# State's products in four quarters of TensorE, and one visit per job, in a kernel of linear attention and two feed-forward layers

## The chip, the cores and the metric

The kernel runs on one core of a Trainium2 chip. The metric is the device time of one execution in microseconds (us). Lower is better. The median over several runs is quoted, and one further execution was profiled.

## The reference

Attention with a decaying state over 768 steps, for 4 batches and 8 heads of 48 features, and behind it two feed-forward layers on the 3,072 tokens:

```python
for t in range(S):
    state = alpha[:, :, t, :, None] * state + np.einsum('bhd,bhe->bhde', k[:, :, t], v[:, :, t])
    y[:, :, t] = np.einsum('bhd,bhde->bhe', q[:, :, t], state)
# x: y with its heads side by side, (3072, 384)
h = x @ w_in                      # (384, 2048)
x = np.maximum(0.01 * h, h) @ w_out
h = x @ w2_in
out = np.where(h > 0.0, h, np.exp(np.minimum(h, 0.0)) - 1.0) @ w2_out
```

## The kernel before

**The feed-forward.** Tokens are taken in units of 256 (two chunks of 128) and blocks of one or two units: 7 blocks in the first layer, 6 in the second. Each block runs over 16 steps of 128 hidden features; a step of a block is a slot, and there are 208 slots. In a slot TensorE runs `first_product(slot + 2)`, nine wide products into `h_ps[slot % 2]`, and `second_product(slot)`, nine more into the three banks `o_ps`. Nine, since each factor is split into a high and a low float32r part (hi*hi, lo*hi, hi*lo) for three tiles. A wide product has 256 columns in the first two blocks (slots 0 to 31) and 512 behind them. Between them ScalarE makes `g` and `g_hi` from `h_ps` (L567, L579), and VectorE makes `g_lo` (L783).

**The attention.** Its work is cut into 24 jobs: job `d` is the unit `d // 2` and two of the four pairs of heads. In a job four groups `i = u * 2 + c` (pair `u`, chunk `c`) stand side by side, and each chunk falls into two halves of 64 steps. The head `0` of a pair lies on partitions 0 to 47, head `1` on 64 to 111, so that products of 48 or 64 rows and columns use one 64 by 64 quarter of TensorE's array each. The steps of a job, by engine:
- VectorE: `scan_decay` (L655), `chain_decays`, `invert` in two parts (L678, a reciprocal each) and `scale` (L684 to L688), which fold the decays into q and k.
- TensorE: `score` (L862, 16 products into the banks `s_ps`) and, in the same function, four transposes of the keys (L869) into `a_ps`. ScalarE copies them to `k_turned` (L539).
- TensorE: `update_states` (L895, 16 products of turned keys and values).
- VectorE: `mask_scores` (L707) and `carry_state` (L735 to L740), a chain of five or six short steps that reads the updates and writes `state_in` and `state`. Each step waits for the one before it.
- TensorE: `attend`. Its inner function `see` multiplies q with the state (L915) in two batches, between which TensorE waits for the semaphore `crossed`, since the two row groups change banks there. Then come the products with the scores (L938).
- ScalarE copies the result (L549, L550), SP moves it into `x_raw` for the feed-forward, and `split_x` on VectorE (L760, L763) makes `x_hi` and `x_lo`. The first product of a block waits for it.

**The order of the work.** Every engine runs its own list in program order, and semaphores are all that ties them. `JOB_SLOT` gives each job from 2 on its slot: 3, 8, 12, 16, 20 and 24 for jobs 2 to 7, then every fourth slot (27, 31, 35 and so on, to 87 for job 23). At `JOB_SLOT[d]` TensorE runs `attend(d - 1)` (from job 8 on; the earlier jobs attend three slots behind their own) and `score(d)`, at `JOB_SLOT[d] + 2` it runs `update_states(d)`, each time ahead of that slot's wide products. Jobs 0 and 1 and some warm-up products stand ahead of slot 0; this part is called the head.

## Time and profile before

| | |
|---|---|
| median of 3 runs | 906.87 us (906.5 to 907.27) |
| the profiled execution | 908.53 us |
| its span in the trace | 906.8 us |
| TensorE (PE) busy | 893.7 us, 99% |
| VectorE (DVE) busy | 498.8 us, 55% |
| ScalarE (ACT) busy | 294.3 us, 32% |
| GpSimd (POOL) busy | 64.9 us, 7% |
| mean granted clock of TensorE | 0.992 |

Times in the rows are counted from the start of the span. PE is TensorE's products, PEld its weight loads. A row of a timeline gives start and duration in us, the engine, the line of the kernel, the operation, its output and inputs, and how many records were merged ("x32"); what follows in brackets is idle time of the engine ahead of it and what ended it ("issue" is nothing that the profile shows). The duration runs from the first start to the last end, and consecutive products overlap, so the pace is read from starts. A product of plain float32 (the small ones of the attention) appears as two records, a wide one as one.

### The profile page before, as it was taken

To read this page: it belongs to the slowest core of one execution; us is meant where nothing else is said; L and a number is where in the kernel's file an instruction comes from. 1 tells how busy PE (TensorE), PEld (TensorE's weight loads), DVE (VectorE), ACT (ScalarE), POOL (GpSimd) and SP (SyncE) were. 2 spreads that over 40 slices of the span, in tenths; PEclk is the share of its full clock that TensorE was granted. 3 is DMA by queue.
4 is the path that set the end of the run, shared out by engine and by line. 5 is a ranking of instruction groups with operands and counts; after the bars stand their busy time and mean duration, and the time that the engine had idled before them with its cause. 6 is when DMAs were issued, how large, how long until landed. Compare 5 with 4: busy or idle time off the path is not lost.

```text
span 906.8 us, 16755 instructions
## 1 busy us (share of the span) xinstructions
PE 893.7 (99%) x6826; PEld 745.2 (82%) x6826; DVE 498.8 (55%) x915; ACT 294.3 (32%) x557; POOL 64.9 (7%) x64
## 2 busy tenths in 40 slices
PE   7999999999999999999999999999999999999998
PEld 5899988888888888888888888888888888888886
DVE  7898876666655556652222465445455454455443
ACT  2353332223223222322334432323322322322322
POOL 7230000000000000000035410000000000000000
PEclk8899999999999999999999999999999999999999
DMA  8745423222112331200023300200200200200101
GB/s 222 187 140 179 97 57 102 56 49 84 49 49 56 95 79 50 84 10 19 19 87 105 126 15 1 70 1 1 70 1 0 70 1 1 70 0 1 35 1 35
DMA packets 50715, 53.85 MB, mean 59 GB/s; under 512 B 8784, under 2 KB 44368, under 8 KB 50640
## 3 DMA queue, kind: packets, MB, share of 16 engines
q1 hardware_dynamic: 47680, 39.72, 15.9%
q0 software_dynamic: 2304, 12.58, 4.2%
q8 instruction: 54, 0.88, 0.4%
q10 hardware_dynamic: 656, 0.49, 0.2%
q14 instruction: 21, 0.17, 0.1%
HBM read 38.62 MB, written 9.44 MB: 53 GB/s over the span
## 4 chain that ended last, share of the span: by engine, by line
PE 96%; DVE 3%; issue 1%; DMA 0%; POOL 0%; DVEq 0%; ACT 0%; POOLq 0%
PE h_ps L959 15%; PE h_ps L961 14%; PE h_ps L960 14%; PE o_ps L976 14%; PE o_ps L975 14%; PE o_ps L974 14%; PE s_ps L915 3%; PE s_ps L895 1%; PE s_ps L862 1%; PE a_ps L869 1%; PE s_ps L938 1%; DVE q_k_decay L678 1%; DVE state_in L735 0%; DMA q_k_decay<-qkd 0%; DVE x_lo L763 0%
## 5 line engine op out<-in xcount | busy, mean ns | idle before, releaser
L783 DVE TENSOR_TENSOR g_lo<-g,g_hi 128x512 fp32r<-128x512 f32 (+1 forms) x208 | 135.4, 651 | 226.0 <-ACT g_hi L579 87.5
L959 PE MATMUL h_ps<-x_hi,w_hi 128*128 128x512 f32 (+1 forms) x624 | 238.2, 382 | 2.1 <-DVE x_lo L763 1.6
L961 PE MATMUL h_ps<-x_hi,w_lo 128*128 128x512 f32 (+1 forms) x624 | 232.8, 373 | 0.0
L960 PE MATMUL h_ps<-x_lo,w_hi 128*128 128x512 f32 (+1 forms) x624 | 232.6, 373 | 0.0
L974 PE MATMUL o_ps<-g_hi,w_hi 128*128 128x512 f32 (+1 forms) x624 | 232.6, 373 | 0.0
L975 PE MATMUL o_ps<-g_lo,w_hi 128*128 128x512 f32 (+1 forms) x624 | 232.5, 373 | 0.0
L976 PE MATMUL o_ps<-g_hi,w_lo 128*128 128x512 f32 (+1 forms) x624 | 232.4, 372 | 0.0
L567 ACT ACTIVATE g<-h_ps 128x512 f32<-128x512 f32 (+1 forms) x112 | 60.2, 537 | 248.6 <-PE h_ps L961 248.6
L959 PEld LDWEIGHTS h_ps<-x_hi,w_hi 128*128 128x128 f32 x624 | 117.3, 188 | 24.6 <-DVE x_lo L763 2.1
L961 PEld LDWEIGHTS h_ps<-x_hi,w_lo 128*128 128x128 f32 x624 | 117.4, 188 | 21.0
L975 PEld LDWEIGHTS o_ps<-g_lo,w_hi 128*128 128x128 f32 x624 | 117.5, 188 | 20.8
L974 PEld LDWEIGHTS o_ps<-g_hi,w_hi 128*128 128x128 f32 x624 | 117.5, 188 | 20.6
L976 PEld LDWEIGHTS o_ps<-g_hi,w_lo 128*128 128x128 f32 x624 | 117.5, 188 | 20.5
L960 PEld LDWEIGHTS h_ps<-x_lo,w_hi 128*128 128x128 f32 x624 | 117.5, 188 | 19.6
L770 DVE TENSOR_SCALAR part<-part 128x512 f32<-128x512 f32 x96 | 44.9, 468 | 115.7 <-ACT part L572 115.7
L572 ACT ACTIVATE part<-h_ps 128x512 f32<-128x512 f32 x96 | 57.4, 598 | 142.8 <-PE h_ps L961 142.8
L583 ACT CAST g_hi<-g 128x512 fp32r<-128x512 f32 x96 | 59.5, 620 | 118.4 <-DVE g L775 118.4
L678 DVE RECIPROCAL q_k_decay<-running 112x260 f32<-112x260 f32 x48 | 84.9, 1771 | 0.8
L484 POOL TENSOR_TENSOR w_lo<-w_raw,w_hi 128x768 fp32r<-128x768 f32 x24 | 46.0, 1920 | 437.1 <-ACT w_hi L559 420.4
L775 DVE TENSOR_TENSOR g<-h_ps,part 128x512 f32<-128x512 f32 x96 | 66.4, 692 | 3.3
L579 ACT ACTIVATE g_hi<-h_ps 128x512 fp32r<-128x512 f32 (+1 forms) x112 | 59.5, 532 | 0.0
L915 PEld LDWEIGHTS s_ps<-q_k_decay,state_in 48*64 48x64 f32 (+1 forms) x680 | 25.3, 129 | 13.6 <-issue 8.2
(81 smaller groups left out, 471.4 us busy)
## 6 DMA issues: line engine op xcount, KB each, us to landing
w_raw<-w_layers POOLq DMA_DIRECT2D x16, 768.0 KB, 5.1
q_k_decay<-qkd SPq DMA_DIRECT2D x32, 224.0 KB, 4.1
x_raw<-x_mid SPq DMA_DIRECT2D x6, 768.0 KB, 6.0
x_mid<-y_out SPq DMA_DIRECT2D x5, 768.0 KB, 4.3
q_k_decay<-qkd SPq DMA_DIRECT2D x16, 227.5 KB, 3.1
q_k_decay<-qkd SPq DMA_DIRECT2D x32, 112.0 KB, 2.8
x_raw<-y_pair SPq DMA_DIRECT2D x69, 48.0 KB, 2.0
v_t<-v_pairs SPq DMA_DIRECT2D x16, 192.0 KB, 4.6
```

The costliest lines, as they stand in the source:

```text
L567: nc.scalar.activation(g[:, s, 0:n], h_ps[s][:, 0:n], ACT.Prelu, alpha=SLOPE).then_inc(g_ready, 1)
L579: nc.scalar.activation(g_hi[:, j % G_SLOTS, 0:n], h_ps[s][:, 0:n], ACT.Prelu, alpha=SLOPE).then_inc(g_hi_ready, 1)
L583: nc.scalar.copy(g_hi[:, j % G_SLOTS, 0:n], g[:, s, 0:n]).then_inc(g_hi_ready, 1)
L678: nc.vector.reciprocal(decay_of(d)[:, part_of], running[:, d % 2, part_of]).then_inc(inverted, 1)
L775: nc.vector.tensor_tensor(g[:, s, 0:n], h_ps[s][:, 0:n], part[:, s, 0:n], ALU.max).then_inc(g_ready, 1)
L783: nc.vector.tensor_tensor(g_lo[:, j % G_SLOTS, 0:n], g[:, s, 0:n], g_hi[:, j % G_SLOTS, 0:n].bitcast(F32), ALU.subtract).then_inc(g_lo_rea ...
L959: mm(ps, w_hi[:, m, cols], x_hi[:, blk % 2, k, 0:n], start=(k == 0), stop=False)
L960: mm(ps, w_hi[:, m, cols], x_lo[:, blk % 2, k, 0:n], start=False, stop=False)
L961: last = mm(ps, w_lo[:, m, cols], x_hi[:, blk % 2, k, 0:n], start=False, stop=(k == KT - 1))
L974: mm(ps, w_hi[:, m, cols], g_hi[:, s, 0:n], start=(m == 0), stop=False)
L975: mm(ps, w_hi[:, m, cols], g_lo[:, s, 0:n], start=False, stop=False)
L976: last = mm(ps, w_lo[:, m, cols], g_hi[:, s, 0:n], start=False, stop=(m == STEPS - 1))
```

## The change

1. `attend` sorts its results by pair instead of by head: the output partitions of a product now follow `u` (the pair), the columns follow head and chunk. `see` issues both `u` of a chunk in a row. The results' rearrangement (`y_half`, `pieces`, `moves`) follows.
2. For jobs from 8 on (`LONE_JOBS`), `update_states(d)` is called inside `attend(d - 1)`, between the two batches with the state, and writes into `a_ps` and `h_ps[1]`. VectorE's `carry_state(d)` moves from slot `JOB_SLOT[d] + 2` to `JOB_SLOT[d]`.
3. At these slots the second product comes first, then TensorE waits for `state_steps`, then comes the first product, which writes the bank of the updates.
4. The turning of the keys is a function of its own, `turn_keys`, and runs one slot earlier for these jobs; VectorE's `scan_decay`, `invert` and `scale` follow one slot earlier, and `split_x` moves ahead of them in a slot (behind `scale`).
5. In the head `update_states(1)` comes ahead of `attend(0)`, ten warm-up products stand behind both `attend`s (before: one between and seven behind), `invert(2, 1)` comes ahead of the splits and `scale(2)` goes to slot 1. At the first unit of a batch `carry_state` takes six steps that read the updates earlier, in place of five. GpSimd's subtractions of the weight steps 2 and 3 wait for the scan of job 2.

```diff
     for d, slot in JOB_SLOT.items():
-        near = d >= 2 + len(EARLY_SLOTS) and d + 1 in JOB_SLOT
+        near = d >= 1 + len(EARLY_SLOTS) and d + 1 in JOB_SLOT
-    STATES_AT = {slot + 2: d for slot, d in SLOT_JOB.items()}
+    LONE_JOBS = FIRST_JOBS + len(EARLY_SLOTS)
+    STATES_AT = {slot + (2 if d < LONE_JOBS else 0): d for slot, d in SLOT_JOB.items()}
+    def turned_at(d):
+        return JOB_SLOT[d] - (1 if d >= LONE_JOBS else 0)
+    TURN_AT = {turned_at(d): d for d in JOB_SLOT}
+    READY_SLOT = {turned_at(d) - 1: d for d in JOB_SLOT}
...
         def update_banks(d):
+            if d >= LONE_JOBS:
+                return a_ps, h_ps[JOB_SLOT[d] % 2]
...
-                        if not layer and m < EARLY_LOWS - 1:
-                            pool.wait_ge(decays_joined, joined_after(FIRST_JOBS - 1))
-                        elif not layer and m == EARLY_LOWS - 1:
-                            pool.wait_ge(decays_joined, joined_after(2))
+                        if not layer and m < EARLY_LOWS:
+                            if m < 2:
+                                pool.wait_ge(decays_joined, joined_after(FIRST_JOBS - 1))
+                            else:
+                                pool.wait_ge(scanned, FIRST_JOBS + 1)
...
             def carry_state(d):
+                if s == 0:
+                    stepped(nc.vector.tensor_copy(seen(0, 1), updates_of(d, 0)[:, :, 0]))
+                    stepped(nc.vector.tensor_tensor(now, updates_of(d, 0)[:, :, 0], decayed(1), ALU.mult))
+                    for u in range(2):
+                        stepped(nc.vector.scalar_tensor_tensor(
+                            seen(1, 0)[:, u], updates_of(d, 1)[:, u, 0], kept[:, u, 1:2], now[:, u], ALU.mult, ALU.add))
...
             def attend(d):
-                def see(i, half, head):
+                def place_of(u, c, half, head, n):
+                    at = HQ + (head * UNIT + c) * HALF
+                    return banks(d)[half][u * ROW_B:u * ROW_B + n, at:at + HALF]
+                def see(c, half, head):
+                    for u in range(2):
+                        n = DH if u else ROW_B
+                        rows = slice(head * ROW_B, head * ROW_B + DH)
+                        at = (u * UNIT + c) * P + half * HALF
+                        found = mm(place_of(u, c, half, head, n), state_in[rows, half, u, c, 0:n], qt[rows, at:at + HALF],
+                                   start=(half, u) not in begun, stop=False, skip_group_check=True)
-                for i in range(GROUPS):
-                    see(i, 0, 1)
-                    last = see(i, 1, 0)
+                for c in range(UNIT):
+                    see(c, 0, 1)
+                    last = see(c, 1, 0)
                 last.then_inc(crossed, 1)
+                if attends_with_next(d) and d + 1 >= LONE_JOBS:
+                    update_states(d + 1)
                 pe.wait_ge(crossed, d + 1)
...
             for slot in range(SLOTS):
+                d = SLOT_JOB.get(slot, 0)
                 if slot in ATTEND_AT:
                     attend(ATTEND_AT[slot])
                 if slot in SLOT_JOB:
-                    score(SLOT_JOB[slot])
-                if slot in STATES_AT:
+                    score(d)
+                if slot in TURN_AT:
+                    turn_keys(TURN_AT[slot])
+                if STATES_AT.get(slot, LONE_JOBS) < LONE_JOBS:
                     update_states(STATES_AT[slot])
-                if slot + LAG < SLOTS:
+                if d >= LONE_JOBS:
+                    second_product(slot)
+                    pe.wait_ge(state_steps, steps_after(d))
                     first_product(slot + LAG)
-                second_product(slot)
+                else:
+                    if slot + LAG < SLOTS:
+                        first_product(slot + LAG)
+                    second_product(slot)
```

Three places in the programs' order follow. L915, L938, L862 and L895 of before are L951, L977, L883 and L923 of the changed kernel; L959 and L974 are L997 and L1012.

TensorE at slot 31, around `crossed` in `attend(8)`, before:

```order
L915 MATMUL s_ps0<-q_k_decay,state_in 48x64
L915 MATMUL s_ps1<-q_k_decay,state_in 64x64
L915 MATMUL s_ps0<-q_k_decay,state_in 48x64
L915 MATMUL s_ps1<-q_k_decay,state_in 64x64
L915 MATMUL s_ps0<-q_k_decay,state_in 64x64 [waits crossed]
L915 MATMUL s_ps1<-q_k_decay,state_in 48x64
L915 MATMUL s_ps0<-q_k_decay,state_in 64x64
L915 MATMUL s_ps1<-q_k_decay,state_in 48x64
```

The same place now, from the third product of the first batch on; L923 is `update_states(9)`:

```order
L951 MATMUL s_ps1<-q_k_decay,state_in 64x64
L951 MATMUL s_ps1<-q_k_decay,state_in 48x64
L951 MATMUL s_ps0<-q_k_decay,state_in 64x64
L951 MATMUL s_ps0<-q_k_decay,state_in 48x64
L951 MATMUL s_ps1<-q_k_decay,state_in 64x64
L951 MATMUL s_ps1<-q_k_decay,state_in 48x64
L923 MATMUL a_ps<-v_t,k_turned 64x48 [waits g_hi_ready,v_loaded0,turn_copied]
L923 MATMUL a_ps<-v_t,k_turned 48x48
L923 MATMUL h_ps1<-v_t,k_turned 64x48
L923 MATMUL h_ps1<-v_t,k_turned 48x48
```

The heads (the two shapes, by output partitions) took turns with the banks before; now both shapes go to a bank in a row, and behind the first batch follow the updates and not the wait for `crossed`.

TensorE at the end of the same visit, from the last product of `score(9)` on, before:

```order
L862 MATMUL s_ps1<-q_k_decay 64x64
L869 MATMUL a_ps<-ident,q_k_decay 128x112 [waits turn_copied]
L869 MATMUL a_ps<-ident,q_k_decay 128x112 x3
L959 MATMUL h_ps1<-x_hi,w_hi 128x512 [waits g_hi_ready]
L960 MATMUL h_ps1<-x_lo,w_hi 128x512
L961 MATMUL h_ps1<-x_hi,w_lo 128x512
L959 MATMUL h_ps1<-x_hi,w_hi 128x512
L960 MATMUL h_ps1<-x_lo,w_hi 128x512
L961 MATMUL h_ps1<-x_hi,w_lo 128x512
L959 MATMUL h_ps1<-x_hi,w_hi 128x512
L960 MATMUL h_ps1<-x_lo,w_hi 128x512
L961 MATMUL h_ps1<-x_hi,w_lo 128x512
```

And now:

```order
L883 MATMUL s_ps1<-q_k_decay 64x64
L1012 MATMUL o_ps0<-g_hi,w_hi 128x256 [waits g_lo_ready,g_hi_ready]
L1013 MATMUL o_ps0<-g_lo,w_hi 128x256
L1014 MATMUL o_ps0<-g_hi,w_lo 128x256
L1012 MATMUL o_ps1<-g_hi,w_hi 128x256
L1013 MATMUL o_ps1<-g_lo,w_hi 128x256
L1014 MATMUL o_ps1<-g_hi,w_lo 128x256
L1012 MATMUL o_ps2<-g_hi,w_hi 128x256
L1013 MATMUL o_ps2<-g_lo,w_hi 128x256
L1014 MATMUL o_ps2<-g_hi,w_lo 128x256
L997 MATMUL h_ps1<-x_hi,w_hi 128x512 [waits g_hi_ready,state_steps]
L998 MATMUL h_ps1<-x_lo,w_hi 128x512
```

The four transposes have left this place (they stand ahead of slot 30's wide products), the second product has moved ahead of the first, and the first now waits for `state_steps`.

VectorE from the `g_lo` of slot 28 on (made in slot 27), before:

```order
L783 TENSOR_TENSOR g_lo<-g,g_hi 128x256
L655 SCALAR_TENSOR_TENSOR running<-q_k_decay,restart 112x520
L667 TENSOR_TENSOR chunk_decay<-running 112x2
L670 TENSOR_TENSOR chunk_decay<-end_decay,running 112x2
L673 COPY end_decay<-running 112x2
L707 COPY_PREDICATED scores<-causal,s_ps 128x256 x2
L783 TENSOR_TENSOR g_lo<-g,g_hi 128x256
L678 RECIPROCAL q_k_decay<-running 112x260
L783 TENSOR_TENSOR g_lo<-g,g_hi 128x256
L735 TENSOR_TENSOR state_in<-state,chunk_decay 112x2x48
L736 TENSOR_TENSOR state_in<-state_in,s_ps 112x2x48
L740 TENSOR_TENSOR state<-state_in,s_ps 112x96
```

And now, from the same `g_lo` on:

```order
L804 TENSOR_TENSOR g_lo<-g,g_hi 128x256
L755 TENSOR_TENSOR state_in<-state,chunk_decay 112x2x48
L756 TENSOR_TENSOR state_in<-state_in,a_ps 112x2x48
L757 TENSOR_TENSOR state<-state_in,h_ps 112x96
L758 TENSOR_TENSOR state_in<-state,chunk_decay 112x2x48
L759 TENSOR_TENSOR state_in<-state_in,a_ps 112x2x48
L761 TENSOR_TENSOR state<-state_in,h_ps 112x96
L692 RECIPROCAL q_k_decay<-running 112x260
L721 COPY_PREDICATED scores<-causal,s_ps 128x256 x2
L804 TENSOR_TENSOR g_lo<-g,g_hi 128x256
L692 RECIPROCAL q_k_decay<-running 112x260
L804 TENSOR_TENSOR g_lo<-g,g_hi 128x256
```

The six state steps of job 8 stood behind two `g_lo` and a reciprocal, and now stand right behind the first `g_lo`; the scan of job 9 has moved ahead of these rows.

## Rows read from the trace of the kernel before

**Rows 1.** The page: the chain that ended last, shares of the span by engine

```profile
PE 96%; DVE 3%; issue 1%; DMA 0%; POOL 0%; DVEq 0%; ACT 0%; POOLq 0%
```


**Rows 2.** Timeline of TensorE around the visit at 308 (start, duration, line, instruction)

```profile
307.48 0.39 PE L975 MATMUL o_ps<-g_lo,w_hi 128*128 128x512 f32 x1
307.70 0.39 PE L976 MATMUL o_ps<-g_hi,w_lo 128*128 128x512 f32 x1
...
309.70 0.65 PE L862 MATMUL s_ps<-q_k_decay 48*64 48x64 f32 x30
310.28 0.60 PE L869 MATMUL a_ps<-ident,q_k_decay 112*128 112x112 f32 x4
310.65 0.47 PE L959 MATMUL h_ps<-x_hi,w_hi 128*128 128x512 f32 x1
...
311.19 0.39 PE L961 MATMUL h_ps<-x_hi,w_lo 128*128 128x512 f32 x1
```


**Rows 3.** Timeline of TensorE's weight loads in the same visit

```profile
308.02 0.55 PEld L915 LDWEIGHTS s_ps<-q_k_decay,state_in 48*48 48x48 f32 x16 [0.35 <-issue]
308.76 0.54 PEld L915 LDWEIGHTS s_ps<-q_k_decay,state_in 48*64 48x64 f32 x16 [0.20 <-PE s_ps L915]
309.16 0.57 PEld L938 LDWEIGHTS s_ps<-part,v_t 64*48 64x48 f32 x32
```


**Rows 4.** Timeline of TensorE around the visit at 319

```profile
318.70 0.39 PE L976 MATMUL o_ps<-g_hi,w_lo 128*128 128x512 f32 x1
319.01 0.68 PE L895 MATMUL s_ps<-v_t,k_turned 64*64 64x48 f32 x32
319.62 0.50 PE L959 MATMUL h_ps<-x_hi,w_hi 128*128 128x512 f32 x1
319.95 0.39 PE L960 MATMUL h_ps<-x_lo,w_hi 128*128 128x512 f32 x1
```


**Rows 5.** Timeline of VectorE between the two visits

```profile
305.12 0.42 DVE L688 TENSOR_TENSOR q_k_decay<-q_k_decay 112x256 f32<-112x256 f32 x1
307.26 0.69 DVE L783 TENSOR_TENSOR g_lo<-g,g_hi 128x512 fp32r<-128x512 f32 x1 [1.73 <-ACT g L567]
...
319.76 0.26 DVE L738 COPY state_in<-s_ps 112x96 f32<-112x96 f32 x1 [0.81 <-PE s_ps L895]
```


**Rows 6.** VectorE and TensorE before slot 32; busy PE, PEld, DVE, ACT, POOL, 40 to 126

```profile
122.35 0.26 DVE L735 TENSOR_TENSOR state_in<-state,chunk_decay 112x96 f32<-112x96 f32 x1 [0.54 <-PE s_ps L895]
...
124.08 1.78 DVE L678 RECIPROCAL q_k_decay<-running 112x260 f32<-112x260 f32 x1
...
126.52 0.50 PE L959 MATMUL h_ps<-x_hi,w_hi 128*128 128x512 f32 x1 [1.20 <-DVE x_lo L763]
...
40.00:126.00 86.00, 84.47 (x1322) 79.25 (x1320) 76.34 (x163) 33.37 (x87) 10.05 (x9) 1.00 0.50 140
```


**Rows 7.** The head: timelines of TensorE, of VectorE and of GpSimd

```profile
18.30 1.91 PE L915 MATMUL s_ps<-q_k_decay,state_in 48*64 48x64 f32 x21 [2.38 <-DVE state_in L736]
...
26.34 4.32 PE L984 MATMUL h_ps<-restart 112*112 112x256 f32 x14
31.01 0.36 PE L959 MATMUL h_ps<-x_hi,w_hi 128*128 128x256 f32 x1 [0.35 <-DVE x_lo L763]
...
14.38 0.25 DVE L740 TENSOR_TENSOR state<-state_in,h_ps 112x96 f32<-112x96 f32 x1
14.67 3.20 DVE L735 TENSOR_TENSOR state_in<-state,chunk_decay 112x96 f32<-112x96 f32 x1
...
28.95 1.92 DVE L763 TENSOR_TENSOR x_lo<-x_raw,x_hi 128x256 fp32r<-128x256 f32 x1
...
14.17 3.58 POOL L484 TENSOR_TENSOR w_lo<-w_raw,w_hi 128x768 fp32r<-128x768 f32 x2
```


**Rows 8.** Stretches of the head: TensorE's busy us (records), granted clock, DMA share, GB/s

```profile
15.00:28.40 13.40, 10.71 (x155) 0.50 0.49 126
28.60:40.00 11.40, 10.94 (x80) 1.00 0.92 219
```

More of the change, by code:

```diff
@@ L330, in steps_after @@
         def steps_after(d):
-            return sum((5, 6, 5)[place(e)[1]] for e in range(d + 1))
+            return sum((6, 6, 5)[place(e)[1]] for e in range(d + 1))
         def moves(d):
@@ L923, in attend @@
-                for i in range(GROUPS):
-                    see(i, 0, 1)
-                    last = see(i, 1, 0)
+                    for u in range(2):
[4 more added lines that the diff above has]
+                                   start=(half, u) not in begun, stop=False, skip_group_check=True)
+                        begun.add((half, u))
@@ new lines, in attend @@
+                for head in range(2):
+                    for c in range(UNIT):
+                        for half in range(2):
+                            tokens = slice(half * HALF, (half + 1) * HALF)
+                            for u in range(2):
+                                i = u * UNIT + c
+                                n = ROW_B if u == 0 and not sees_state(d, c, half) else DH
+                                at = (2 * i + head) * DH
+                                last = mm(place_of(u, c, half, head, n), v_t[tokens, d % NB, at:at + n],
+                                          scores_of(d, head)[tokens, i * HALF:(i + 1) * HALF],
+                                          start=False, stop=True, skip_group_check=True)
@@ L989, in _ @@
             score(0)
+            turn_keys(0)
             update_states(0)
             score(1)
+            turn_keys(1)
+            update_states(1)
             attend(0)
-            update_states(1)
-            warm_up(1)
             attend(1)
-            warm_up(7)
+            warm_up(10)
             for j in range(LAG):
```

86 lines of the change are left out of this document (38 added, 48 removed).

## The prediction

> **What bounds the kernel now.** I read the chain that ended last first [rows 1]: 96% of it is TensorE's, 3% VectorE's. So the questions are what TensorE spends outside its 3,744 wide products, and where it stands still.
>
> A wide product of 512 columns starts 0.227 us after the one before it (307.48 and 307.70 in [rows 2]). The timeline of TensorE shows what interrupts that pace. In the steady part (jobs 8 to 23, four slots apart) each job costs two interruptions. The first holds the previous job's `attend`, then `score` and the turning of the keys: from the wide product at 307.70 to the next at 310.65 are 2.95 us, 2.72 more than the pace, and 0.09 more are lost until 311.19. I call it the long visit, 2.81 us [rows 2]. The second, two slots later, is `update_states` alone: 0.92 us from 318.70 to 319.62, that is 0.69 over the pace, with 0.13 behind it (0.10 of that until 319.95), so 0.82 us [rows 4]. Together 3.63 us a job, 58 us for 16 jobs.
>
> The weight loads split the long visit [rows 3]. The small products stand twice in the trace, so 16 of them are 32 records. `attend`'s products with the state (L915) go in two batches of 16 records; the rows last 0.55 and 0.54 us, less one load of 0.12 that is 27 ns a record. Its products with the scores (L938) load 32 records in 0.57 us, 14 ns a record, and `score` (L862) takes 0.65 less 0.22 us for 30, also 14 [rows 2, 3]. Between the two state batches lies a wait of 0.20 us (`crossed`).
>
> VectorE bounds nothing in the steady part, but it is nearly full at the beginning: 76.3 of 86 us from 40 to 126 us [rows 6]. There TensorE waits 1.20 us at 126.52 for `x_lo`, at the end of a chain of state steps, reciprocal and split [rows 6].
>
> **State's products in four quarters.** L915 now alternates two column groups within one row group and the two row groups between them, as L938 and L862 already do; before, a batch used two of the four 64 by 64 quarters. If it then runs at 14 ns a record, a batch of 16 takes 0.22 us in place of 0.43 [rows 3]: two batches, -0.42 us. The nearest rows for the other bound are L915's own, 27 ns, no gain. I take 14, since L938 has the same shapes and the same order of quarters. What the Trainium skill says against it, in TensorE: Matmul & The Clock Gate, section "Wait — 56ns, not 53.3ns?": the spacing from start to start of matmuls never falls below some 25 ns. By that page the state's products would stay where they are, and the sum would end at 896. The rows of L938 and L862 are already at 14 ns a record, against the rule.
>
> **One visit per job.** Per job from 8 on:
> - The short visit goes: -0.82. Its 32 records come into the long one: 0.68 less the last one's 0.22 is +0.46 [rows 4].
> - They stand between the two state batches, where TensorE waited 0.20 us. They last longer than that wait, so it should be gone: -0.20 [rows 3]; bound 0 if the semaphore is asked too late.
> - The four transposes leave the visit: from 310.28 to 310.65, -0.37 [rows 2]. Alone among wide products they cost at least that; above it, the 0.13 that follows an interruption [rows 4]. I take +0.45.
> - The quarters: -0.42.
>
> That is -0.90 a job, -14.4 us for 16 jobs. The bounds are -0.27 (no quarters, the wait stays) and -0.98.
>
> **The added wait.** Behind the visit the second product now comes first, and then TensorE waits until VectorE has done the state's steps, because the updates lie in the bank that the next first product writes. Everything on TensorE is queued behind that wait. The price from rows: `score` begins at 309.70 [rows 2], and the last products of `attend` end 0.2 later, at 309.9. VectorE starts 0.07 us after what it waits for (319.69 to 319.76, [rows 4, 5]) and six steps take 1.73 us (122.35 to 124.08, [rows 6]); with 0.1 for the way back TensorE may go on 1.9 us after `attend`. On TensorE `score` lasts until 310.35, wide products start 0.07 before such an end (319.62 against 319.69), and nine of them take 2.04 and 0.13 us: 2.55 us after `attend`. So 0.65 us are left where slots are 512 wide, and the wait costs nothing. At slots 27 and 31 the second product has 256 columns, 0.12 us each: 1.2 in place of 2.17 us, 1.6 us after `attend`, a stall of 0.3 each, +0.6 us. VectorE must be free: the `g_lo` that stands ahead of the steps ends at 307.95, 1.9 us before `attend` does [rows 5], and the scan of the next decays, which stood behind it, now lies one slot earlier. VectorE may thus be 2.6 us late before a steady visit stalls.
>
> Turning the keys a slot earlier needs scaled keys a slot earlier. They are made after the `g_lo` of two slots before the visit; scaling takes four operations of 0.42 us [rows 5], and more than a slot of wide products (4.1 us) lies between, so I cost it at nothing. Without that cover it would be up to 1.7 us a job. ScalarE copies the turned keys one slot earlier in the same 0.5 us, and SP's loads are asked for two jobs ahead as before: nothing.
>
> **The early part.** Jobs 2 to 6 and job 23 attend in visits of their own, 6 times -0.42 is -2.5 us.
>
> **The head** (until the first wide product at 31.01, [rows 7]). Now `update_states(1)` follows `turn_keys(1)` at once, and both `attend`s come behind. Before, `attend(0)` waited until 18.30 for the state. On VectorE the third state step (L735, both operands in SBUF) lasted from 14.67 to 17.87, 3.20 us in place of 0.26, while GpSimd subtracted weights (14.17 to 17.75); the step just ahead of it, which reads PSUM (L740, 14.38), took 0.25 in the same time. In the new form every step before the second `seen` reads PSUM, so I expect 0.25 each. The new order of times: keys of job 1 turned at 15.9 as now, copied by 16.5, updates 1.1 us at the low clock (twice 0.46 and the tail, [rows 4]), so 17.6; `attend(0)` and then `attend(1)` about 2.0 us each at the low clock, since the state batches halve. Both are done at 21.9, where the warm-up behind `attend(1)` now starts at 26.3. Behind it on VectorE: a copy, then two reciprocals (3.4 us) where one stood, to 25.7, and the first split by 26.4; its 1.92 us at 28.95 should become 0.4, since GpSimd's subtraction of the next weights will be over by then. On TensorE ten warm-up products follow from 21.6. Seven took 4.3 us, the first part at half clock: the granted clock is 0.50 from 15 to 28.4 us (the lower of the two levels, 1.2 GHz) and 1.00 after [rows 8]; it rose 2 us after the warm-up had begun. Ten then end at 27.3 or so. So the first wide product comes at 27.3 in place of 31.0: -3.7 us. Bounds: -4.4 (x is ready at 26.6) and -0.9 (the clock stays low until 28.5 and the warm-up ends at 30.1).
>
> **Between the head and slot 32** VectorE's work is the same, reordered. From the state steps of job 8 to the split for slot 32 VectorE now has about 9.3 us of work (steps 1.7, two reciprocals 3.4 and scaling 1.4 from [rows 5, 6], mask, two `g_lo` and the split some 2.8), TensorE from the end of that `attend` 7.7 us (`score` 0.7 with its change, 1.2, five half slots of 256 columns at 1.08, the turn 0.45); the stall at 126.52 stays and grows. TensorE comes earlier by the quarters, VectorE only as far as its idle time shrinks. I add +1.0; bounds 0 and +3.5 (all savings before slot 32 except the head's).
>
> **Sum.** -14.4 + 0.6 - 2.5 - 3.7 + 1.0 = -19.0 us. The profiled execution took 908.53 us (span 906.8 and 1.7 around it), so 889.5; the median of the runs is 1.66 below it, so **887.5** after rounding.
>
> **Rivals.**
> - *It works better* (0.07): turned keys cost 0.37, the early VectorE follows: 884 and less, down to 880.
> - *The quarters give nothing* (0.10), the change not doing what it says: the batches stay at 27 ns. 22 attends lose 0.42: +9.2, 896.5. For it: no row shows the state's operands in this form. Against: L938 does.
> - *VectorE becomes the bound* (0.13), at the beginning or at the new wait: +3.5 at the beginning or 0.5 at each of 14 visits, 891 to 895. For it: 76 of 86 us busy. Against: 1.9 us of slack in the steady part.
> - *Slower* (0.04): the new wait alone. It decides where it costs 19/16 = 1.2 us at every visit, so where the state steps begin 3.8 us late; 4.5 us late gives 0.7 more each, +11, 918 at most. Two reciprocals (3.5) together ahead of the steps would not reach it. Against: [rows 5].
> - *No change* (0.02): the same wait at about that price.
>
> My forecast holds 0.64, with 884 to 890.5 of its own. The range, 881 to 896.5, takes in the bounds of the terms and VectorE as the bound, and touches the case without quarters. A measurement tells 0.2% (1.8 us) from no change: faster 0.94, same 0.02, slower 0.04.
>
> **What would show it.** Right: L915's batches in 0.34 us or less; no wait between them in visits with updates; no gap of 0.9 us two slots behind a visit; the transposes between wide products with 0.4 to 0.5 us; from slot 35 on no wait of the first products for the state's steps; the first wide product at 27 to 28 us; about 0.9 us less from job to job. Wrong: L915 still at 27 ns, a wait of its first product (L997) on VectorE in the steady part, a first wide product later than 30, or a stall of more than 3 us ahead of slot 32.

## The result, and the profile after

| | before | changed |
|---|---|---|
| median on the same chip, 4 runs each | 907.07 us (906.5 to 908.64) | 898.71 us (896.9 to 899.64) |
| the profiled execution | 908.53 us | 899.64 us |
| its span | 906.8 us | 896.3 us |

The ratio is 0.9898, with a 95% interval of 0.9881 to 0.9914. The change makes the kernel faster, by 8.4 us where 19 were forecast; 898.7 lies 2.2 us above the end of the range. The profiled execution, against which the sum was made, became 8.9 us shorter.

Two events divide every trace: the start of the first wide product, and the start of the first wide product of 512 columns (before: 124.46; it belongs to slot 32's work). They give three stretches, the **head**, the **early part** and the **rest**. The second and third columns are the prediction's terms put into these stretches (rest: 15 of the 16 lone jobs, job 23's `attend`, slot 31's wait).

| stretch, us | before | predicted | changed | measured |
|---|---|---|---|---|
| head | 31.01 | -3.7 | 29.69 | -1.3 |
| early part | 93.46 | -2.7, or -1.7 with the late VectorE | 101.00 | +7.5 |
| rest | 782.34 | -13.6 | 765.61 | -16.7 |
| span | 906.8 | -19.0 | 896.3 | -10.5 |

The dividing line is not neutral: in the changed kernel the turning of job 9's keys stands just ahead of it and not behind it, which puts some 0.4 us (0.9 with the wait for those keys) into the early part and takes 0.4 out of the rest.

So the rest came out better than forecast, and the first 130 us lost what was missing. The page shows it in two lines: the chain that ended last, where VectorE and transfers now have a share [rows 1], and among the groups the idle time ahead of L997 (us after the second bar).

```profile
PE 93%; DVE 4%; DMA 1%; issue 1%; SPq 1%; POOL 0%; ACT 0%; DVEq 0%; POOLq 0%
...
L997 PE MATMUL h_ps<-x_hi,w_hi 128*128 128x512 f32 (+1 forms) x624 | 236.8, 379 | 5.6 <-POOL w_lo L498 3.2
```

**The steady visit.** TensorE and its weight loads, to be read beside [rows 2, 3]:

```profile
304.08 0.39 PE L1014 MATMUL o_ps<-g_hi,w_lo 128*128 128x512 f32 x1
304.39 0.46 PE L951 MATMUL s_ps<-q_k_decay,state_in 48*64 48x64 f32 x16
...
306.39 0.50 PE L1012 MATMUL o_ps<-g_hi,w_hi 128*128 128x512 f32 x1
306.74 0.40 PE L1013 MATMUL o_ps<-g_lo,w_hi 128*128 128x512 f32 x1
```

```profile
304.39 0.32 PEld L951 LDWEIGHTS s_ps<-q_k_decay,state_in 48*64 48x64 f32 x16 [0.35 <-issue]
304.61 0.15 PEld L923 LDWEIGHTS h_ps<-v_t,k_turned 64*48 64x48 f32 x2
...
305.04 0.37 PEld L951 LDWEIGHTS s_ps<-q_k_decay,state_in 48*48 48x48 f32 x15
305.28 0.57 PEld L977 LDWEIGHTS s_ps<-part,v_t 64*48 64x48 f32 x32
305.74 0.59 PEld L883 LDWEIGHTS s_ps<-q_k_decay 48*64 48x64 f32 x32
```

The first batch takes 0.32 us less one load of 0.12: 0.20 us for the 15 records that follow the first, 13 ns each. Before they took 0.43, 29 ns each (the prediction divided by 16 and had 27). `update_states` (L923) stands directly behind it, and the second batch behind that with no idle time. From 304.08 to 306.39 are 2.08 us more than the pace, with the tail 2.15 to 2.24 over the 14 visits from 137 us on (forecast: 2.81 + 0.46 - 0.20 - 0.37 - 0.42 = 2.28). The transposes now stand alone and cost 0.31 of gap and 0.10 behind it, together 0.41 to 0.44 (forecast 0.45) [rows 4]:

```profile
299.56 0.39 PE L1014 MATMUL o_ps<-g_hi,w_lo 128*128 128x512 f32 x1
299.79 0.55 PE L894 MATMUL a_ps<-ident,q_k_decay 112*128 112x112 f32 x4
300.10 0.48 PE L997 MATMUL h_ps<-x_hi,w_hi 128*128 128x512 f32 x1
```

A job costs 2.64 us where it cost 3.63. VectorE's steps begin when `attend` is done and end 0.5 us before the nine products of `second_product` do [rows 5]:

```profile
306.18 0.26 DVE L749 COPY state_in<-a_ps 112x96 f32<-112x96 f32 x1 [1.85 <-PE s_ps L977]
...
307.66 0.25 DVE L761 TENSOR_TENSOR state<-state_in,h_ps 112x96 f32<-112x96 f32 x1
307.95 1.78 DVE L692 RECIPROCAL q_k_decay<-running 112x260 f32<-112x260 f32 x1
```

At slot 27, where those products have 256 columns, TensorE waits for it, and the stretch loses 0.43 us; at slot 31 it loses 0.53:

```profile
124.26 0.39 PE L997 MATMUL h_ps<-x_hi,w_hi 128*128 128x256 f32 x1 [0.18 <-DVE state L761]
```

**The head.** VectorE, TensorE and the clock, beside [rows 7, 8]:

```profile
14.54 0.57 DVE L752 SCALAR_TENSOR_TENSOR state_in<-h_ps,chunk_decay,state 112x48 f32<-112x48 f32 x2
...
20.14 0.26 DVE L749 COPY state_in<-a_ps 112x96 f32<-112x96 f32 x1 [3.63 <-PE s_ps L977]
...
24.39 3.41 DVE L692 RECIPROCAL q_k_decay<-running 112x260 f32<-112x260 f32 x2
27.71 0.23 DVE L781 CAST x_hi<-x_raw 128x256 fp32r<-128x256 f32 x1
```

```profile
21.73 1.29 PE L951 MATMUL o_ps<-q_k_decay,state_in 48*64 48x64 f32 x21 [1.74 <-DVE state_in L759]
...
23.93 6.11 PE L1022 MATMUL h_ps<-restart 112*112 112x256 f32 x20
29.69 0.47 PE L997 MATMUL h_ps<-x_hi,w_hi 128*128 128x256 f32 x1
```

The 3.20 us step is gone (0.57 for the two that stand in its place). But VectorE then stands still for 3.63 us, until `attend(0)` is done (`carry_state` waits for its semaphore `y_ready`), since job 1's steps write the buffer that `attend(0)` reads, and TensorE in turn waits 1.74 for them.

**The early part.** In slot 8 VectorE, GpSimd and TensorE read:

```profile
56.93 0.29 DVE L781 CAST x_hi<-x_raw 128x256 fp32r<-128x256 f32 x1 [3.21 <-DMA x_raw<-y_pair]
57.26 0.43 DVE L784 TENSOR_TENSOR x_lo<-x_raw,x_hi 128x256 fp32r<-128x256 f32 x1
57.60 0.95 DVE L709 TENSOR_TENSOR w_lo<-w_raw,w_hi 128x768 fp32r<-128x768 f32 x1
58.47 1.23 DVE L669 TENSOR_TENSOR_SCAN running<-q_k_decay,restart 112x520 f32<-112x520 f32 x1
...
62.85 1.85 DVE L755 TENSOR_TENSOR state_in<-state,chunk_decay 112x96 f32<-112x96 f32 x1
```

```profile
59.15 0.53 POOL L476 DMA_DIRECT2D w_raw<-w_layers  x1 [7.22 <-DVE w_lo L709]
61.11 3.48 POOL L498 TENSOR_TENSOR w_lo<-w_raw,w_hi 128x768 fp32r<-128x768 f32 x1 [1.44 <-issue]
```

```profile
58.61 0.39 PE L997 MATMUL h_ps<-x_hi,w_hi 128*128 128x256 f32 x1 [2.03 <-DVE w_lo L709]
...
64.65 0.58 PE L997 MATMUL h_ps<-x_hi,w_hi 128*128 128x256 f32 x1 [3.01 <-POOL w_lo L498]
...
130.32 0.60 PE L894 MATMUL a_ps<-ident,q_k_decay 112*128 112x112 f32 x4 [0.40 <-DVE q_k_decay L702]
```

The split waits 3.21 us for a transfer, and behind it on VectorE stand the weight subtraction L709 for the next weights (two waits follow on TensorE, 2.03 and 3.01 us), the scan and the mask. In the kernel before these had all been done when the split's turn came, and it began with no wait:

```profile
58.63 0.29 DVE L760 CAST x_hi<-x_raw 128x256 fp32r<-128x256 f32 x1
```

At the first product of 512 columns (130.32 and the rows after it) TensorE now waits 0.40 us for the keys to turn, where it had waited 1.20 for `x_lo` two us behind that product [rows 6]. The clock shows a further price; the windows give busy us with the number of records, granted clock, DMA share, GB/s:

```profile
60.00:64.60 4.60, 1.63 (x41) 1.37 (x39) 4.60 (x6) 1.37 (x3) 3.48 (x1) 1.00 0.51 171
64.70:68.00 3.30, 3.30 (x15) 3.30 (x16) 3.09 (x8) 1.03 (x3) 1.72 (x1) 0.50 0.02 5
68.10:72.00 3.90, 3.81 (x86) 3.46 (x85) 2.52 (x7) 1.67 (x6) 0.59 (x2) 1.00 0.47 143
```

Behind the wait of 3.01 us the granted clock was 0.50 for 3.3 us, in which 15 wide products took 0.22 us each in place of 0.12: 1.5 us.

### The profile page after: what moved, and what is told of

Read it like the earlier page. It is cut to its first block, busy times and chain, and to the rows that moved or that the text cites. A ratio compares the mean times of both kernels' runs of the same rounds, so it can differ in the third digit from the quotient of the medians.

```text
span 896.3 us, 16792 instructions
## 1 busy us (share of the span) xinstructions
PE 876.8 (98%) x6830; PEld 734.9 (82%) x6830; DVE 496.4 (55%) x923; ACT 295.3 (33%) x557; POOL 65.0 (7%) x64
## 4 chain that ended last, share of the span: by engine, by line
PE 93%; DVE 4%; DMA 1%; issue 1%; SPq 1%; POOL 0%; ACT 0%; DVEq 0%; POOLq 0%
PE h_ps L997 15%; PE o_ps L1012 14%; PE h_ps L999 14%; PE h_ps L998 14%; PE o_ps L1014 14%; PE o_ps L1013 14%; PE s_ps L951 2%; DVE q_k_decay L692 1%; PE s_ps L977 1%; PE s_ps L883 1%; DMA x_raw<-y_pair 1%; PE a_ps L894 1%; PE h_ps L1022 1%; SPq L417 1%; PE a_ps L923 0%
## 5 line engine op out<-in xcount | busy, mean ns | idle before, releaser
L997 PE MATMUL h_ps<-x_hi,w_hi 128*128 128x512 f32 (+1 forms) x624 | 236.8, 379 | 5.6 <-POOL w_lo L498 3.2
L1012 PE MATMUL o_ps<-g_hi,w_hi 128*128 128x512 f32 (+1 forms) x624 | 234.8, 376 | 0.0
L997 PEld LDWEIGHTS h_ps<-x_hi,w_hi 128*128 128x128 f32 x624 | 117.8, 189 | 27.1 <-POOL w_lo L498 3.4
L1012 PEld LDWEIGHTS o_ps<-g_hi,w_hi 128*128 128x128 f32 x624 | 117.9, 189 | 21.4
L999 PEld LDWEIGHTS h_ps<-x_hi,w_lo 128*128 128x128 f32 x624 | 117.8, 189 | 20.8
L1014 PEld LDWEIGHTS o_ps<-g_hi,w_lo 128*128 128x128 f32 x624 | 117.8, 189 | 20.8
L1013 PEld LDWEIGHTS o_ps<-g_lo,w_hi 128*128 128x128 f32 x624 | 117.9, 189 | 20.2
L784 DVE TENSOR_TENSOR x_lo<-x_raw,x_hi 128x256 fp32r<-128x256 f32 (+1 forms) x54 | 32.4, 599 | 1.9
```

What stands on the lines that cost most here:

```text
L997: mm(ps, w_hi[:, m, cols], x_hi[:, blk % 2, k, 0:n], start=(k == 0), stop=False)
L999: last = mm(ps, w_lo[:, m, cols], x_hi[:, blk % 2, k, 0:n], start=False, stop=(k == KT - 1))
L1012: mm(ps, w_hi[:, m, cols], g_hi[:, s, 0:n], start=(m == 0), stop=False)
L1013: mm(ps, w_hi[:, m, cols], g_lo[:, s, 0:n], start=False, stop=False)
L1014: last = mm(ps, w_lo[:, m, cols], g_hi[:, s, 0:n], start=False, stop=(m == STEPS - 1))
```

## Experiments

Three questions were open. Theory A: the early loss is the place of `split_x` ahead of other work. Theory F: the head's loss is the new order. And: how much belongs to each half of the steady gain? Each kernel was timed beside the kernel before on its own chip (medians of before 908.06 to 908.5, and 907.07 beside the changed kernel), so medians from different chips compare to about 1 us. For every profiled execution the three stretches:

| kernel | head | early | rest | median, us | ratio (95%) |
|---|---|---|---|---|---|
| before | 31.01 | 93.46 | 782.34 | | 1 |
| changed | 29.69 | 101.00 | 765.61 | 898.71 | 0.9898 (0.9881 to 0.9914) |
| e1_split_back | 29.83 | 93.95 | 765.62 | 890.89 | 0.9814 (0.9793 to 0.9836) |
| e2_lows_first | 29.75 | 100.21 | 765.64 | 897.62 | 0.9893 (0.9871 to 0.9915) |
| e3_quarters_only | 28.96 | 91.81 | 775.73 | 897.69 | 0.9887 (0.9866 to 0.9907) |
| e4_lone_from_10 | 29.58 | 98.24 | 766.08 | 895.68 | 0.9869 (0.9847 to 0.9891) |
| e5_back_lone_from_10 | 29.04 | 91.61 | 767.65 | 891.04 | 0.9813 (0.9801 to 0.9826) |
| e6_back_no_lone | 30.50 | 91.23 | 775.67 | 898.41 | 0.9894 (0.9882 to 0.9907) |
| e7_back_no_quarters | 32.03 | 95.53 | 772.74 | 902.59 | 0.9941 (0.9921 to 0.996) |
| e8_before_split_first | 31.09 | 97.88 | 780.83 | 912.99 | 1.0056 (1.0042 to 1.007) |
| e9_back_old_head | 25.64 | 94.78 | 765.58 | 888.80 | 0.9787 (0.9775 to 0.98) |
| e11_merged_only | 29.26 | 95.86 | 772.79 | 899.56 | 0.9903 (0.9885 to 0.992) |
| e12_back_old_te_head | 27.64 | 93.87 | 765.59 | 889.47 | 0.9793 (0.9777 to 0.9809) |

Kernels with the same head differ in it by up to 1.5 us from one execution to another (29.04 to 30.50 in the changed kernel, e1, e2, e4, e5 and e6), so less than that is no finding.

**The place of the split.** e1 moves it back in the changed kernel:

```diff
-                for blk, i, k in SPLIT_AT.get(slot, ()):
-                    split_x(blk, i, k)
                 for m in DVE_LOWS.get(slot, ()):
                     make_w_low(m)
...
                 if slot in SLOT_JOB:
                     mask_scores(SLOT_JOB[slot])
+                for blk, i, k in SPLIT_AT.get(slot, ()):
+                    split_x(blk, i, k)
```

> The changed kernel with one part undone: split_x stands again at the end of VectorE's slot, behind the weight subtractions, the scan, the reciprocals and the mask. Theory A (head of line): in slot 8 VectorE stood 3.21 us in front of split_x for the DMA of x_raw, and the weight subtraction L709 behind it was late, then the weight load and GpSimd's subtraction behind that; TensorE waited 2.0 and 3.0 us for them and then ran 3.4 us at half clock. Then this kernel has none of these waits and takes 5.5 to 6.5 us less than the changed one, 892 to 893.5. Rival B (volume): VectorE is the bound until slot 32 whatever its order, and TensorE meets the lost time further on; then the gain is under 2 us, 897 or more, and the first wide product of slot 30 starts within 2 us of 130.7.

Measured: 890.89 us, 7.8 below the changed kernel and so more than the 5.5 to 6.5 expected; 7.05 us of it are in the early part of the profiled execution. In the same slot:

```profile
56.13 0.77 DVE L721 COPY_PREDICATED part<-causal,s_ps 128x256 f32<-128x256 int32 x2
57.27 0.29 DVE L781 CAST x_hi<-x_raw 128x256 fp32r<-128x256 f32 x1 [0.37 <-DMA x_raw<-y_pair]
```

```profile
60.36 0.39 PE L997 MATMUL h_ps<-x_hi,w_hi 128*128 128x256 f32 x1 [0.88 <-POOL w_lo L498]
```

The transfer lands when it did, but VectorE loses 0.37 us to it and TensorE 0.88 where it lost 5.04; the clock stays at 1.00. Theory A holds.

e8 does the opposite in the kernel before: the split goes ahead of the weight subtractions, nothing else changes.

```diff
+                for blk, i, k in SPLIT_AT.get(slot, ()):
+                    split_x(blk, i, k)
                 for m in DVE_LOWS.get(slot, ()):
                     make_w_low(m)
...
                 if slot in SLOT_JOB:
                     mask_scores(SLOT_JOB[slot])
-                for blk, i, k in SPLIT_AT.get(slot, ()):
-                    split_x(blk, i, k)
```

> The kernel before with one edit alone: in each of VectorE's slots split_x stands ahead of the weight subtractions, scan, reciprocals and mask instead of behind them. Theory A: VectorE then waits in slot 8 for the DMA of x_raw here too, some 3 us, with the weights of steps 11 and 12 behind it: 4 to 7 us slower than before, 911 to 914. Rival E: the wait hurts only because the changed kernel reaches slot 8 earlier than its loads; then under 2 us, within 0.2% of before.

Measured: 912.99 us, slower by 4 to 7 tenths of a per cent, and the loss is in the early part (+4.4). The same wait of VectorE, a wait of TensorE behind it and the same low clock stand in a kernel with none of the other edits:

```profile
59.00 0.29 DVE L760 CAST x_hi<-x_raw 128x256 fp32r<-128x256 f32 x1 [3.38 <-DMA x_raw<-y_pair]
```

```profile
60.67 0.39 PE L959 MATMUL h_ps<-x_hi,w_hi 128*128 128x256 f32 x1 [2.26 <-DVE w_lo L695]
```

```profile
61.00:64.30 3.30, 3.30 (x18) 3.30 (x16) 3.27 (x7) 1.38 (x3) 1.66 (x2) 0.50 0.59 181
```

e2 asked whether the weight subtractions are all that matters behind that wait; they go ahead of the split, the scan and the mask stay behind it.

```diff
-                for blk, i, k in SPLIT_AT.get(slot, ()):
-                    split_x(blk, i, k)
                 for m in DVE_LOWS.get(slot, ()):
                     make_w_low(m)
+                for blk, i, k in SPLIT_AT.get(slot, ()):
+                    split_x(blk, i, k)
```

> The changed kernel with one swap: VectorE's weight subtractions of a slot come ahead of split_x, which still comes ahead of the scan, the reciprocals and the mask. Theory A: only what stands behind the wait and feeds the weights matters, so this gives nearly all of what e1_split_back gives, 892 to 894; the wait of VectorE for x_raw stays at about 2 us in slot 8 and delays g_lo only, which has 5 us of slack. If the reciprocals behind the wait matter too (rival C), this is 1 us or more above e1_split_back. Rival B (volume): 897 or more.

This missed: 897.62 us, a gain of 0.8 in the early part. TensorE now waits for the mask, and again 3 us for GpSimd's subtraction, which began 1.9 us later than in e1 (60.38, behind a later `g_lo`) and took 3.48 us in place of 1.81:

```profile
60.18 0.67 PE L923 MATMUL s_ps<-v_t,k_turned 64*64 64x48 f32 x32 [1.40 <-DVE part L721]
63.91 0.58 PE L997 MATMUL h_ps<-x_hi,w_hi 128*128 128x256 f32 x1 [3.06 <-POOL w_lo L498]
```

The time is where the rival "volume" had been put, but e1 has the same volume of work and takes 890.89 us, so that rival falls. It is the whole queue behind a waiting instruction that counts, not its first member. Why GpSimd's subtraction took twice its time here is open (see the last section), and so is how much of this miss is due to it.

**The two halves of the steady gain.** e3 is the kernel before with the new `see`, `place_of` and sorting by pair, and nothing else:

```diff
-                for i in range(GROUPS):
-                    see(i, 0, 1)
-                    last = see(i, 1, 0)
+                for c in range(UNIT):
+                    see(c, 0, 1)
+                    last = see(c, 1, 0)
                 last.then_inc(crossed, 1)
                 pe.wait_ge(crossed, d + 1)
```

> The kernel before with the state's products in four quarters alone (attend's order and places), nothing else changed. Theory: two batches of 0.43 us become 0.22 each in 22 visits, 9.2 us less, 897.5 to 898.5, of which up to 2 us before slot 32 may go into the wait for x_lo there (1.2 us before), so 897.5 to 900. The rule of the Trainium skill (TensorE: Matmul & The Clock Gate), no spacing below 25 ns, would give 1 us less at most, 906.

Measured: 897.69 us, -10.4 at the medians. Both batches show the new rate:

```profile
300.64 0.32 PEld L921 LDWEIGHTS s_ps<-q_k_decay,state_in 48*64 48x64 f32 x16 [0.35 <-issue]
301.19 0.32 PEld L921 LDWEIGHTS s_ps<-q_k_decay,state_in 48*64 48x64 f32 x16 [0.23 <-PE s_ps L921]
```

e7 takes the quarters out of e1, with `update_states` still between the batches:

```diff
-                for c in range(UNIT):
-                    see(c, 0, 0)
-                    see(c, 1, 1)
+                for i in range(GROUPS):
+                    see(i, 0, 0)
+                    see(i, 1, 1)
```

> The changed kernel with the splits back behind the mask, and the state's products in two quarters again; everything else changed. The same kernel with four quarters took 890.89 us. If the quarters are worth in the changed order what they were worth in the order of before, this takes 900 to 901.5 us, with a merged visit longer by 0.4 to 0.45 in each of 14 slots and in the early visits. Rival (in the merged visit another limit takes over, so that the quarters bring less): 894 to 898.

Measured: 902.59 us, 11.7 above e1 and so a little more than expected. The profiled execution is longer by 2.2 us in the head, 1.6 in the early part and 7.1 in the rest. The 7.1 are the quarters' (15 visits of 0.45 and 0.4 at job 23); in the head e7's granted clock was also still 0.50 from 28 to 30 us, where e1's was 1.00, so those 2.2 us are not the quarters' alone. Its merged visit is 2.67 us against 2.22.

e11 is the other half alone: one visit per job and the new state step, with two quarters and the orders of before in the head and for the splits.

```diff
-                for c in range(UNIT):
-                    see(c, 0, 1)
-                    last = see(c, 1, 0)
+                for i in range(GROUPS):
+                    see(i, 0, 1)
+                    last = see(i, 1, 0)
                 last.then_inc(crossed, 1)
                 if attends_with_next(d) and d + 1 >= LONE_JOBS:
                     update_states(d + 1)
```

> Half of the change alone: one visit per job from job 8 on and the new state step, with the state's products in two quarters, the head and the splits in the order of before. Theory A (the two halves of the gain add; the head and the splits ahead took away the rest): the kernel that has both halves in the old orders took 888.80 us and before took 908; the quarters alone brought 9.4 to 10.4 us, so this one brings the remaining 9 to 10: 898 to 899.5 us, a steady visit of about 2.65 plus a turn of 0.43. Rival (the halves overlap, the merged visit is only short because its products of state alternate among quarters): above 901 us.

Measured: 899.56 us, -8.9, at the edge of what was expected. The merged visit is 2.67 and the turn 0.43, together 3.10 against 3.63. With the quarters' -10.4 the two halves add up to -19.3; the kernel with both in the old orders (e9, below) is 19.6 below before. The rival, that they overlap, falls.

e6 goes the other way, e1 with no job that shares its visit:

```diff
-    LONE_JOBS = FIRST_JOBS + len(EARLY_SLOTS)
+    LONE_JOBS = JOBS
```

> As e1_split_back, but no job has its updates inside attend: all jobs keep update_states two slots behind, the keys turned in their own visit and the old order of the products; quarters and head stay changed. It prices one visit per job. From the trace of the changed kernel a steady job costs 2.63 us outside the pace; without merging I expect 3.21 (3.63 of before less 0.42). 14 jobs of 0.58 are 8.1 us, less the 2 us that jobs 8 and 9 now lose: 896.5 to 898. Rival: if the merged visit's gain came from somewhere else (the wide products behind it run closer), this is within 3 us of e1_split_back.

Measured: 898.41 us, 7.5 above e1 and 0.4 above what was expected. In the rest the merging is worth 10.05 us, and in the early part it costs 2.7. Part of both is bookkeeping: 1.20 us of the 10.05 are the wait for `x_lo` [rows 6], which stands behind the first product of 512 columns in e6 and has gone in e1, where TensorE comes to that place later; and the turning of job 9's keys, 0.9 us with its wait, stands ahead of the line in e1 and behind it in e6.

e4 (on e2) and e5 (on e1) let the sharing begin two jobs later, to see whether the early part is short of VectorE's time for it.

```diff
-    LONE_JOBS = FIRST_JOBS + len(EARLY_SLOTS)
+    LONE_JOBS = FIRST_JOBS + len(EARLY_SLOTS) + 2
```

> As e2_lows_first, and one visit per job only from job 10 on (slot 35, where every second product has 512 columns); jobs 8 and 9 keep their updates two slots behind and turn their keys in their own slot. Theory D: with 256 columns the added wait and the keys a slot earlier (TensorE waited 0.4, 0.4, 0.2 and 0.2 us there, and 1.1 us for the keys of job 7, which then stand behind a reciprocal of job 8) cost as much as the merged visits of two jobs give (2 us): within 1 us of e2_lows_first, and better by up to 1.5 if the crowding before slot 27 was the larger part. Rival: merging pays in these slots as in the others, then it is 2 us slower.

> As e1_split_back, and one visit per job only from job 10 on. e1_split_back still loses at jobs 8 and 9, where slots are 256 wide: 1.15 us for the keys of job 7, 0.9 for those of 8, 0.6 for those of 9, and 0.4 twice at the added wait. Theory D: those 3.5 us go and the two merged visits' own gain (1.2) goes with them, so 1.5 to 2.5 us below e1_split_back, 888.5 to 889.5. Rival: VectorE has the same work before slot 32 and TensorE waits there for x_lo instead (1.4 us before): equal to e1_split_back within 0.5.

Measured: e4 895.68 against e2's 897.62, a little more than expected (the two spreads do not overlap except for one execution of e4, 895.33 to 897.18 against 896.86 to 900.83); e5 891.04 against 890.89, the same, so theory D missed there and its rival was right. In e5 the early part is 2.3 us shorter and the rest 2.0 longer, and the old wait is back:

```profile
122.71 0.50 PE L997 MATMUL h_ps<-x_hi,w_hi 128*128 128x512 f32 x1 [1.20 <-DVE x_lo L784]
```

VectorE's chain ahead of slot 32 gives this time back whichever way the visits are cut. In e1 a second of its waits is in sight, for the keys of job 7, which stand behind a reciprocal of job 8 that now comes a slot earlier:

```profile
104.48 0.33 PE L883 MATMUL s_ps<-q_k_decay 48*64 48x64 f32 x6 [1.09 <-DVE q_k_decay L702]
```

**The head.** e12 is e1 with TensorE's head as before, e9 is e1 with the head of all engines as before; both keep the new state step. TensorE's part of the edit:

```diff
             score(1)
             turn_keys(1)
-            update_states(1)
             attend(0)
+            update_states(1)
+            warm_up(1)
             attend(1)
-            warm_up(10)
+            warm_up(7)
```

> As e1_split_back with the head of the kernel before: update_states(1) between the two attends, one and seven warm-up products, one reciprocal ahead of the splits and one behind, the scaling of job 2 ahead of slot 0, GpSimd's old waits; the state steps keep their new form. With the old head and quarters alone the first wide product came at 28.96 us, with the new head at 29.7 to 29.8. Theory F (the new head gives nothing by itself: carry_state(1) waits for attend(0), which still reads the state, so attend(1) ends only 2 us earlier, and three more warm-up products and a second reciprocal take that back): first wide product at 28 to 29 us and 1 to 2 us less in all, 889 to 890. Rival: the new head pays: 1 us or more above e1_split_back.

> The changed kernel with the splits back behind the mask, and TensorE's head alone as before (job 0's attending ahead of job 1's state products, warm-up in two parts, 9 products instead of 10); VectorE's and GpSimd's head as changed. Theory F (the changed head is late because job 1's state step waits for job 0's attending, which now stands behind job 1's state products): most of the shift comes back, job 1's attending begins near 21 instead of 21.9, but both reciprocals of job 2 still stand ahead of the first split, so the first wide product is at 27 to 28 (29.8 with the changed head, 25.6 with all of the old head): 889.5 us. Rival (the head's loss is VectorE's order, not TensorE's): first wide product stays at 29 to 30 and the time at 891.

Measured: the first wide product at 27.64 in e12 and at 25.64 in e9, where e1 has 29.83. The medians are 1.4 us (e12, as expected) and 2.1 us (e9) below e1.

The 2.2 us of e12 are TensorE's order: `attend(1)` begins 1.1 us earlier (20.82 for 21.93 in e1), and the seven warm-up products behind it took 4.77 us, 1.3 less than the ten of e1 (6.06):

```profile
23.02 4.77 PE L1022 MATMUL h_ps<-restart 112*112 112x256 f32 x14
```

The further 2.0 us of e9 came sooner than expected (25.64 where 28 to 29 was put), and they can't be put down to VectorE's and GpSimd's order. One reciprocal less ahead of it does bring the first split from 26.81 to 24.74. But the first wide product also stands behind the warm-up, and there the two executions differ in the clock. Busy us of TensorE with its records come first after the length, the granted clock is the third number from the end; e9:

```profile
14.00:18.00 4.00, 3.88 (x92) 3.29 (x96) 2.22 (x8) 1.84 (x3) 3.55 (x2) 0.50 0.89 216
20.00:22.00 2.00, 1.42 (x57) 0.99 (x56) 1.86 (x5) 0.00 (x0) 0.54 (x1) 0.96 0.83 337
```

```profile
22.14 3.27 PE L1021 MATMUL h_ps<-restart 112*112 112x256 f32 x14
25.64 0.36 PE L996 MATMUL h_ps<-x_hi,w_hi 128*128 128x256 f32 x1 [0.23 <-DVE x_lo L784]
```

And e12:

```profile
14.00:18.00 4.00, 3.87 (x92) 3.29 (x96) 2.22 (x8) 1.84 (x3) 3.56 (x3) 0.50 1.04 230
20.00:22.00 2.00, 1.42 (x29) 0.95 (x32) 1.86 (x5) 0.00 (x0) 0.00 (x0) 0.50 0.86 340
```

From 14.05 us until `attend(1)` begins at 20.8, TensorE's rows in the two are the same to 0.02 us, and yet the clock came up at 20.2 in e9 and at 26.1 in e12. With the clock of e12 the warm-up in e9 would have ended near 27.8 and the first wide product would have come no sooner than in e12 (an estimate from the 4.77 us above). The mean granted clock of the profiled execution of e9 is 0.996, that of its other three 0.992 to 0.993, and the kernel before has both kinds too (905.14 us at 0.996, 908.53 at 0.990). For what the old order of VectorE and GpSimd is worth by itself there are only the 0.7 us between the medians of e12 and e9, taken on two chips, so no gain of it is shown.

Theory F holds for TensorE's part: the changed head is late by its own order. e9 has the lowest median of the study, 888.80 us, about 10 us below the changed kernel; e12 at 889.47 lies within its spread (887.90 to 889.52).

## Why the prediction was wrong, step by step

- **One visit per job, and the quarters** (-0.90 a job): right, and a little small. Measured is -1.0 a job (2.64 against 3.63); in the rest 15 jobs make -15, job 23's `attend` -0.4, the stall of 1.2 us for `x_lo` that was to stay and grow is gone (TensorE now comes later to that place), the turning of job 9's keys (0.4) has moved ahead of the dividing line, and slot 31 loses 0.5: -16.5 of the -16.7. The stall was not costed that way; that 1.2 us is luck, and is paid for in the early part. Of the single terms the crossed wait of 0.20 went as costed, the updates took their 0.46, the transposes 0.43 for 0.45. The quarters gave 13 ns a record where 14 was taken from the rows of L938. The Trainium skill (TensorE: Matmul & The Clock Gate, "Wait — 56ns, not 53.3ns?") has starts never closer than some 25 ns; the rows here show 16 records in 0.32 us, so for products that go round four 64 by 64 quarters the measurement decides against it, and the rival "the quarters give nothing" was refuted by e3 (897.69 against 908.06).
- **The added wait**: right. No stall at slots of 512 columns, and about 0.4 and 0.5 us lost at slots 27 and 31 where 0.3 each were put. The rival by which it makes the kernel slower did not come near.
- **The head** (-3.7): wrong, -1.3 (-0.5 to -2.0 over the six executions with this head). The step that failed is "both are done at 21.9". It counted TensorE's work in its new order and left out that VectorE's steps for job 1 write the buffer that `attend(0)` reads: 3.63 us idle, job 1's steps at 20.14, `attend(1)` at 21.73 and the warm-up at 23.93, two and a third us later than costed. The new state steps took 0.25 to 0.29 us each, as costed. Of what else shortened the head, e3 (quarters alone, 28.96) and e11 (new state step and no new order, 29.26) show some 2 us each against the 31.01 of before, but in both the clock also came up earlier, at 27.2 and 26.7 where before has 28.5, and how much of the 2 us is that is open. What TensorE's new order itself brings is a loss of 2.2 us in the head (e12 against e1, both at a mean clock of 0.992), 1.4 of it left in the medians.
- **Between the head and slot 32** (+1.0 under "VectorE's work is the same, reordered"): wrong, and this is most of the miss. The work is the same; the waits are not. `split_x` waits for a transfer, and ahead of weight subtraction, scan and mask it makes them all wait. The diff and the list of the change named the move, and no term costed it. Measured by e1, it is worth 7.05 us in the early part, 7.8 at the medians. With the split back the early part is +0.5 against before where -1.7 was forecast; against before the rows of e1 show -1.7 in the five early visits (forecast -2.1), nothing at job 8 (forecast -0.6), +1.2 at the keys of job 7, +0.9 for the keys of job 9 (0.4 of it a wait, the rest only the place of the dividing line), +0.5 for `w_lo` (a wait of 0.88 where before had 0.43) and -0.5 at the first products. The +1.0 costed for a late VectorE thus came at other places than slot 32, and as more; no run separates these.
- **VectorE as the bound at the beginning** was a rival, at +3.5. It had the right engine and the right stretch, but the wrong mechanism: not too much work, but idle time in front of work. That is why its bound of +3.5, all that the change saves ahead of slot 32 outside the head, was too low: a wait has no such bound.

With the two failed terms as measured and the rest at -13.6, the sum would have been -1.3 + 7.5 - 13.6 = -7.4; with the measured rest it is -10.5. One slip of arithmetic changes nothing: the sum leads to 887.9 (908.53 - 19.0 - 1.66) and not to 887.5.

## What to carry to other kernels

When an edit moves an instruction that waits for a transfer or another engine, cost it like a new wait: list what is queued behind it at its new place, up to the next point where the queue was idle anyway, and for each item who waits for it. Before one moves a chain forward, look at which buffer its results overwrite and who still reads it. Small products with a 64 by 64 footprint should go round all four quarters of the array, in every batch: here this alone gave 10 us for a different order of the same products.

## What the hardware showed that was not expected

- **A stall of TensorE costs twice.** Behind a wait of 3.01 us the granted clock was 0.50 for 3.3 us (64.7 to 68.0), worth 1.5 us more; e8 shows 0.50 from 61.0 to 64.3 behind a wait of 2.26 us. In e1, whose longest wait there is 0.88 us, it stayed at 1.00, and so it did behind the 1.20 us of the kernel before [rows 6].
- **GpSimd's subtraction took 3.48 us in place of 1.83** in the changed kernel, e2 and e4, and beside its end VectorE's L755 (two operands in SBUF) took 1.85 in place of 0.25: from 62.85 to 64.70, where GpSimd's row ends at 64.59. For L755 this agrees with the Trainium skill (SBUF — State Buffer, "SBUF: two separate sides"): of a VectorE operation with two SBUF inputs and a GpSimd operation that reads SBUF the one that begins first holds their shared ports to its end. It is the same picture as the 3.20 us step in [rows 7]. What held GpSimd in those rows is open: in e1 and e8 it took 1.81 and 1.82 us beside a reciprocal too. The `g_lo` at 62.58, ahead of L755, also has two operands in SBUF and took 0.36 us beside GpSimd's row, where the one at 59.96 in e1 took 0.63; so GpSimd may not yet have held the ports there, which no run tested. Of the wait of 3.01 us it is up to 1.65.
- **The same work on TensorE got the full clock at different times.** It came up at 20.2 us in the profiled execution of e9 and at 26.1 in that of e12, whose rows of TensorE are alike from 14.05 to 20.8; in the changed kernel it came up at 27.1. That is why 14 records of warm-up took 3.27 us in e9 and 4.77 in e12. A difference of 2 us in the head between two single executions may be no more than this.
